# An attention and two-MLP kernel on one core: the first tile's maxima and down-weight residues moved, keys pooled on two engines, and the hand-over to the second MLP reordered

**Profiler page.** One profiled execution on the slowest core, in us unless ns is written; L12 is line 12 of the kernel. 1 busy time (PEld: TensorE's weight loads), 2 busy tenths in 40 slices (PEclk: granted clock), 3 DMA queues, 4 the chain that ended last, 5 costly groups with the idle time before them and its releaser, 6 DMA issues.

```text
span 1298.8 us, 19668 instructions
## 1 busy us (share of the span) xinstructions
PE 1284.1 (99%) x5657; PEld 1054.1 (81%) x5657; DVE 984.5 (76%) x1740; ACT 909.0 (70%) x1574; POOL 412.6 (32%) x319
## 2 busy tenths in 40 slices
PE   7999999999999999999999999999999999999998
PEld 5778888888888888888888888888888888888886
DVE  6897877867778778687787786877867868778765
ACT  5767777777667776777777767777777667776765
POOL 4645224053151340522504315224053151340400
PEclk9999999999999999999999999999999999999999
DMA  9000000001000000000000100001001000000000
GB/s 380 20 17 25 25 8 32 16 16 32 8 24 24 8 32 8 24 24 16 24 24 8 32 8 24 24 8 32 16 16 32 8 24 24 8 24 8 17 17 9
DMA packets 17935, 36.81 MB, mean 28 GB/s; under 512 B 3456, under 2 KB 3584, under 8 KB 17280
## 3 DMA queue, kind: packets, MB, share of 16 engines
q1 hardware_dynamic: 17632, 36.54, 8.5%
q10 hardware_dynamic: 288, 0.07, 0.0%
HBM read 30.22 MB, written 6.39 MB: 28 GB/s over the span
## 4 chain that ended last, share of the span: by engine, by line
PE 97%; DVE 2%; DMA 1%; SPq 0%; ACT 0%; issue 0%; DVEq 0%
PE ps_y L848 14%; PE ps_y L844 14%; PE ps_y L845 14%; PE ps_h L848 13%; PE ps_h L844 13%; PE ps_h L845 13%; PE ps_x L848 2%; PE ps_s L844 2%; PE ps_x L844 2%; PE ps_x L845 2%; PE ps_s L848 2%; PE ps_s L845 2%; DMA down_full<-kvT 1%; PE ps_y L903 0%; SPq L310 0%; DVE running_max L651 0%
## 5 line engine op out<-in xcount | busy, mean ns | idle before, releaser
L737 DVE SCALAR_TENSOR_TENSOR g_lo<-ps_h,g_hi 128x512 fp32r<-128x512 f32 x384 | 262.6, 689 | 189.0 <-ACT g_hi L528 183.7
L380 POOL TENSOR_TENSOR s_sb<-s_sb,max_sb 128x512 f32<-128x512 f32 x138 | 178.4, 1328 | 685.4 <-DMA max_sb<-max_row 685.4
L532 ACT ACTIVATE g_full<-ps_h 128x512 f32<-128x512 f32 x384 | 229.8, 599 | 189.5 <-PE ps_h L848 178.8
L528 ACT ACTIVATE g_hi<-ps_h 128x512 fp32r<-128x512 f32 x384 | 226.3, 596 | 152.3 <-PE ps_h L848 151.8
L848 PE MATMUL ps_y<-g_lo,down_hi 128*128 128x512 f32 x768 | 299.1, 389 | 2.2 <-DVE g_lo L737 2.2
L844 PE MATMUL ps_y<-g_hi,down_hi 128*128 128x512 f32 x768 | 299.0, 389 | 0.0
L845 PE MATMUL ps_y<-g_hi,down_lo 128*128 128x512 f32 x768 | 298.7, 389 | 0.0
L747 DVE TENSOR_TENSOR g_lo<-g_full,g_hi 128x512 fp32r<-128x512 f32 x384 | 264.8, 695 | 42.3 <-ACT g_hi L536 35.7
L848 PEld LDWEIGHTS ps_y<-g_lo,down_hi 128*128 128x128 f32 x768 | 144.2, 188 | 33.2 <-DVE g_lo L737 3.1
L845 PEld LDWEIGHTS ps_y<-g_hi,down_lo 128*128 128x128 f32 x768 | 144.2, 188 | 30.0
L392 POOL TENSOR_TENSOR exp_sum<-exp_sum,s_sb 128x512 f32<-128x512 f32 x92 | 140.1, 1523 | 89.4 <-ACT s_sb L509 88.8
(11 more groups left out here) (172 smaller groups left out, 1717.5 us busy)
## 6 DMA issues: line engine op xcount, KB each, us to landing
inv_sb<-inv_row SPq DMA_DIRECT2D x24, 256.0 KB, 3.1
outT<-out_sb SPq DMA_DIRECT2D x24, 256.0 KB, 2.0
q_raw<-qT SPq DMA_DIRECT2D x23, 256.0 KB, 2.7
max_sb<-max_row SPq DMA_DIRECT2D x23, 256.0 KB, 3.1
w_raw<-kvT SPq DMA_DIRECT2D x4, 512.0 KB, 5.4
kv_raw<-kvT SPq DMA_DIRECT2D x4, 512.0 KB, 11.7
g_full<-kvT SPq DMA_DIRECT2D x2, 512.0 KB, 7.7
down_full<-kvT SPq DMA_DIRECT2D x2, 512.0 KB, 9.4
```

The costliest lines, as they stand in the source:

```text
L380: nc.gpsimd.tensor_tensor(s_sb[:, c, :], s_sb[:, c, :], max_sb[:], ALU.subtract).then_inc(diff_done, 1)
L528: nc.scalar.activation(g_hi[:, f % RING, :], ps_h[:, f % RING, :], ACT.Relu).then_inc(act_done, 1)
L532: nc.scalar.activation(g_full[:, f % RING, :], ps_h[:, f % RING, :], ACT.Gelu_apprx_sigmoid).then_inc(act_done, 1)
L737: nc.vector.scalar_tensor_tensor(g_lo[:, f % RING, :], ps_h[:, f % RING, :], 0.0, f32(g_hi[:, f % RING, :]), ALU.max, ALU.subtract).then_i ...
```

**Timings so far.**

| what | before |
|---|---|
| time, median of 3 | 1300.91 us |
| time of the profiled execution | 1300.55 us |
| its span | 1298.8 us |
| granted TensorE clock | 1.00 of full speed |
| PE (TensorE) busy | 1284.1 us, 99% |
| DVE (VectorE) busy | 984.5 us, 76% |
| ACT (ScalarE) busy | 909.0 us, 70% |
| POOL (GpSimd) busy | 412.6 us, 32% |
| PE share of the chain that ended last | 97% |

**Reference program.**

```python
# attention: 12288 queries, 768 keys after 4x4 mean pooling, C = 128
kv_pool = kv.reshape(B, H // r, r, W // r, r, C).mean(axis=(2, 4))
k = v = kv_pool.reshape(B, -1, C) @ w_sr
s = scale * (q @ k.transpose(0, 2, 1))
a = np.exp(s - s.max(-1, keepdims=True))
a /= a.sum(-1, keepdims=True) + 1e-09
x = (a @ v)
# first MLP, d_ff = 2048
h = x @ w_in
g = np.maximum(h, 0.0) + alpha * np.minimum(h, 0.0)
y = g @ w_out
# second MLP, d_ff = 2048
h = y @ w_in2
out = (h * (1.0 / (1.0 + np.exp(-1.702 * h)))) @ w_out2
```

**Change tried.** In the prologue, kv's last piece is loaded and pooled in two halves; GpSimd sums the windows of the second half of the eleventh piece by four foldings. On TensorE the last keys and values come before the fifth chunk's first scores, and `scores(0, 4)` comes after the transposes; ScalarE's casts of the first up weights are spread differently, the fourth behind the first down cast. The four `first_down_lo` move from VectorE to GpSimd. On VectorE the three `token_max(0, ...)` move from the prologue into the first tile (f = 3, 4, 6), and `first_inverse` from f = 5 to f = 7. In every tile, `divide` multiplies twice out of PSUM (once into `y_hi`, once in place) instead of once into SBUF with a cast, and TensorE does the hi passes of chunks 0 and 1 before their lo passes, in the second MLP of every tile and in the first MLP of the first.

```diff
--- before.py
+++ after.py
@@ -47,6 +47,7 @@
     SCALE = float(C) ** -0.5
     EPS = 1e-09
     KV_CHUNKS = KEYS // KV_KEYS
+    POOLINGS = KV_CHUNKS + 1
     PIECES = FF // PIECE
     assert C == P and KEYS % P == 0 and TOK <= 512 and CH % RING == 0 and LAG < RING and KC == 6
 
@@ -64,9 +65,9 @@
     MAX_AT = (11, 12, 13)
 
     FIRST_EXP_AT = {8: 0, 9: 1, 10: 2, 12: 3, 13: 4, 15: 5}
-    FIRST_SUMS_AT = 5
+    FIRST_SUMS_AT = 7
     DOWN_HI_AT = {0: 1, 2: 2, 3: 3}
-    DOWN_LO_AT = {1: 1, 3: 2, 4: 3}
+    FIRST_MAX_AT = (3, 4, 6)
     W2_HI_AT = {1: (0,), 2: (1,), 4: (2,), 5: (3, 4), 6: (5,), 7: (6, 7)}
     MIX_AT = (6, 7, 8, 9)
     MIX_SPLIT_AT = 11
@@ -117,7 +118,7 @@
         max_sb = sb("max_sb", [P, TOK])
         inv_sb = sb("inv_sb", [P, TOK])
         exp_sum = sb("exp_sum", [P, TOK])
-        y_full = sb("y_full", [P, TOK])
+        q0_raw = sb("q0_raw", [P, TOK])
         a_hi = sb("a_hi", [P, A_RING, TOK], F32R)
         a_lo = sb("a_lo", [P, A_RING, TOK], F32R)
         x_hi = sb("x_hi", [P, TOK], F32R)
@@ -157,7 +158,7 @@
         kv_slots = [buf[:, i * span:(i + 1) * span] for buf in (w_raw[0], w_raw[1], w_in1T_sb, down_full) for i in range(2)]
         kv_slots += [kv_raw[:, i].rearrange("p k w -> p (k w)") for i in range(KV_RING)]
 
-        q0_raw, q0_hi, q0_lo = y_full, y_hi, y_lo
+        q0_hi, q0_lo = y_hi, y_lo
         running_max0, max_row0 = exp_sum, max_sb
         squares = pooled[:, 0:TOK]
 
@@ -182,6 +183,8 @@
         warm_made = sem("warm_made")
         lines_cleared = sem("lines_cleared")
         pooled_made = sem("pooled_made")
+        pool_folded = sem("pool_folded")
+        pool_pooled = sem("pool_pooled")
         kv_mul = sem("kv_mul")
         kv_out = sem("kv_out")
         k_hi_made = sem("k_hi_made")
@@ -242,7 +245,7 @@
         y_hi_made = sem("y_hi_made")
         y_split = sem("y_split")
         w_in = [sem(f"w_in{i}") for i in range(5)]
-        kv_in = [sem(f"kv_in{i}") for i in range(KV_SLOTS)]
+        kv_in = [sem(f"kv_in{i}") for i in range(KV_SLOTS + 1)]
 
         def f32(ap):
             return ap.bitcast(F32)
@@ -271,6 +274,16 @@
         def casts_before(f, on_act):
             return sum((j in CAST_ON_ACT) == on_act for j in range(f))
 
+        def kv_parts(c):
+            if c < KV_CHUNKS - 1:
+                return [slice(0, span)]
+            return [slice(0, span // 2), slice(span // 2, span)]
+
+        FOLDED = KV_CHUNKS - 2
+
+        def dve_parts(c):
+            return [slice(0, span // 2)] if c == FOLDED else kv_parts(c)
+
         block = ctx.enter_context(nc.Block())
 
         @block.sync
@@ -306,8 +319,9 @@
                 sp.dma_start(outT[:, bass.ds(t * TOK, TOK)], out_sb[:]).then_inc(out_stored, DMA)
 
             for c in range(KV_CHUNKS):
-                src = kvT[:, c * span:(c + 1) * span]
-                sp.dma_start(kv_slots[c], src).then_inc(kv_in[c], DMA)
+                for i, part in enumerate(kv_parts(c)):
+                    src = kvT[:, c * span + part.start:c * span + part.stop]
+                    sp.dma_start(kv_slots[c][:, part], src).then_inc(kv_in[c + i], DMA)
                 if c == 1:
                     sp.dma_start(q0_raw[:], qT[:, 0:TOK]).then_inc(q0_in, DMA)
                 if c == 4:
@@ -318,7 +332,8 @@
             sp.dma_start(w_raw[1][:], w_out1).then_inc(w_in[1], DMA)
             sp.wait_ge(pooled_made, 6)
             sp.dma_start(w_in1T_sb, w_in1T).then_inc(w_in[2], DMA)
-            sp.wait_ge(pooled_made, KV_CHUNKS)
+            sp.wait_ge(pooled_made, POOLINGS)
+            sp.wait_ge(pool_pooled, 1)
             sp.dma_start(w_raw2[:, 0:FF], w_in2).then_inc(w_in[3], DMA)
             sp.dma_start(w_raw2[:, FF:2 * FF], w_out2).then_inc(w_in[4], DMA)
             load_queries(2)
@@ -357,6 +372,19 @@
                 nc.gpsimd.tensor_tensor(v_lo[:, c, :], v_full[:, c % 2, :], f32(v_hi[:, c, :]),
                                         ALU.subtract).then_inc(v_lo_made, 1)
 
+            def fold_windows():
+                src = kv_slots[FOLDED][:, span // 2:span].rearrange("p (k w) -> p k w", w=WINDOW)
+                pool.wait_ge(kv_in[FOLDED], DMA)
+                half, step = WINDOW // 2, 0
+                while half > 1:
+                    nc.gpsimd.tensor_tensor(src[:, :, 0:half], src[:, :, 0:half], src[:, :, half:2 * half],
+                                            ALU.add).then_inc(pool_folded, 1)
+                    half, step = half // 2, step + 1
+                    pool.wait_ge(pool_folded, step)
+                keys = slice(FOLDED * KV_KEYS + KV_KEYS // 2, (FOLDED + 1) * KV_KEYS)
+                nc.gpsimd.tensor_tensor(pooled[:, keys].rearrange("p (k o) -> p k o", o=1), src[:, :, 0:1], src[:, :, 1:2],
+                                        ALU.add).then_inc(pool_pooled, 1)
+
             def scale_rows(src, factors, dst, i):
                 chunks = CH // PIECES
                 src, dst = (w[:, piece(i)].rearrange("p (j c) -> p j c", j=chunks) for w in (src, dst))
@@ -398,6 +426,11 @@
             def first_down_weighed(i):
                 pool.wait_ge(down0_scaled, i + 1)
                 scale_rows(w_raw[1], one_less, w_raw[1], i).then_inc(down0_weighed, 1)
+
+            def first_down_lo(i):
+                pool.wait_ge(down0_hi_made, i + 1)
+                nc.gpsimd.tensor_tensor(down_lo[0][:, piece(i)], w_raw[1][:, piece(i)], f32(down_hi[0][:, piece(i)]),
+                                        ALU.subtract).then_inc(down0_lo_made, 1)
 
             def second_down_lo(i):
                 pool.wait_ge(down1_hi_made, i + 1)
@@ -419,6 +452,7 @@
             keys_values_lo(2)
             queries_lo(1)
             keys_values_lo(3)
+            fold_windows()
             keys_values_lo(4)
             keys_values_lo(KC - 1)
             first_up_lo(0)
@@ -428,10 +462,15 @@
             for i in range(PIECES):
                 first_down_alpha(i)
                 first_down_weighed(i)
-                if i >= 1:
+                if 1 <= i < PIECES - 1:
                     first_up_lo(i)
+            first_down_lo(0)
+            first_up_lo(PIECES - 1)
+            first_down_lo(1)
             second_up_lo(0)
+            first_down_lo(2)
             second_up_lo(1)
+            first_down_lo(3)
             subtract_max(0)
             second_up_lo(2)
             second_up_lo(3)
@@ -594,17 +633,18 @@
             keys_values_hi(4)
             scores_to_sbuf(0, 2)
             keys_values_hi(KC - 1)
+            first_up_hi(0)
             scores_to_sbuf(0, 3)
-            first_up_hi(0)
+            first_up_hi(1)
             scores_to_sbuf(0, 4)
-            for i in range(1, PIECES):
-                first_up_hi(i)
+            first_up_hi(2)
             max_to_sbuf()
             scores_to_sbuf(0, KC - 1)
             for c in range(KC):
                 first_exponentials(c)
                 first_exponentials_hi(c)
             first_down_hi(0)
+            first_up_hi(3)
             attended_hi(0)
             for f in range(LAG):
                 relu_hi(0, f)
@@ -727,11 +767,6 @@
                 nc.vector.tensor_tensor(a_lo[:, c % A_RING, :], s_sb[:, c, :], f32(a_hi[:, c % A_RING, :]),
                                         ALU.subtract).then_inc(a_split, 1)
 
-            def first_down_lo(i):
-                dve.wait_ge(down0_hi_made, i + 1)
-                nc.vector.tensor_tensor(down_lo[0][:, piece(i)], w_raw[1][:, piece(i)], f32(down_hi[0][:, piece(i)]),
-                                        ALU.subtract).then_inc(down0_lo_made, 1)
-
             def relu_lo(t, f):
                 dve.wait_ge(act_done, t * UPS + (f + 1))
                 nc.vector.scalar_tensor_tensor(g_lo[:, f % RING, :], ps_h[:, f % RING, :], 0.0,
@@ -754,17 +789,17 @@
             def divide(t):
                 dve.wait_ge(y_complete, t * 2 + 1)
                 dve.wait_ge(inv_in, t * DMA + DMA)
-                nc.vector.tensor_tensor(y_full[:], ps_y1[:], inv_sb[:], ALU.mult).then_inc(y_made, 1)
+                nc.vector.tensor_tensor(y_hi[:], ps_y1[:], inv_sb[:], ALU.mult).then_inc(y_hi_made, 1)
+                dve.wait_ge(y_hi_made, t + 1)
+                nc.vector.tensor_tensor(ps_y1[:], ps_y1[:], inv_sb[:], ALU.mult).then_inc(y_made, 1)
                 dve.wait_ge(y_made, t + 1)
-                nc.vector.tensor_copy(y_hi[:], y_full[:]).then_inc(y_hi_made, 1)
-                dve.wait_ge(y_hi_made, t + 1)
-                nc.vector.tensor_tensor(y_lo[:], y_full[:], f32(y_hi[:]), ALU.subtract).then_inc(y_split, 1)
+                nc.vector.tensor_tensor(y_lo[:], ps_y1[:], f32(y_hi[:]), ALU.subtract).then_inc(y_split, 1)
 
             def tile(t, attend, score):
                 for f in range(LAG, CH):
                     relu_lo(t, f)
-                    if first(t) and f in DOWN_LO_AT:
-                        first_down_lo(DOWN_LO_AT[f])
+                    if first(t) and f in FIRST_MAX_AT:
```

(61 more changed lines are left out.)

**Forecast.** TensorE was taken to bound the kernel, with gains only in the first 75 us and the last tile: 2.2 + 1.1 + 0.2 + 0.8 + 0.3 = 4.6 us off 1300.9, giving 1296.3 us, 8 in 10 between 1295.3 and 1298.1 us.

**Outcome.** The kernel needs nearly the same time, 0.22% more.

The changed kernel takes 1303.75 us, the median of 17 runs (1302.99 to 1304.51), against 1300.91 us before: a ratio of 1.0022, with a 95% interval of 1.0015 to 1.0029. It is slower by 2.8 us, where 4.6 us less were forecast. The profiled execution took 1303.38 us, with a span of 1301.6 us.

The account below looks back on a forecast made before the run.

Parts of the forecast that it names:

- would start hardly earlier while TensorE is 3 to 4 us ahead: First tile: tile 1's subtraction on GpSimd, at 53.18 us after waiting 7.35 us for the maxima, would start hardly earlier.
- several microseconds of slack: First tile: ScalarE stalls before its exponentials, but several microseconds remain before TensorE reads them.
- The prediction's case for the other side: First tile: GpSimd's extra down_lo and late maxima stall ScalarE; TensorE waits some 5 us; 1301.5 us; slower overall 0.03.
- The 2.2 us of waits for g_lo: First tile: TensorE's 2.2 us wait for the ReLU's g_lo all comes back once maxima and down_lo leave VectorE's queue.
- The prologue's 0.8 us: Prologue: last keys taken before the fifth chunk's scores bring maximum, exponentials and x_hi forward by about 0.8 us.
- 0.3 us at the first up passes: After the prologue: the first up passes save some 0.3 us more.
- The hand-over's 1.1 us in the first tile: Hand-over to the second MLP, first tile: reading PSUM and four hi passes ahead free about 1.1 us of waits.
- 0.2 us in the last: Hand-over, last tile: y_hi comes earlier, y_lo later than before, leaving only some 0.2 us of gain.

**Why the prediction was wrong.**

**The main cause.** The change moved the last three steps of the maximum over tile 1's scores from VectorE's prologue into the first tile. The maximum was stored 2.08 us later, its way through DRAM took 1.4 us longer, and GpSimd's subtraction, which the exponentials and the attention products wait for, started at 56.66 instead of 53.18 us. TensorE came to the first attention product at 57.7 us and waited there for 2.6 us. With that move alone taken back the kernel took 1301.0 instead of 1303.75 us. With it made in the kernel before (and the inverse of the softmax sums behind it), that took 1306.15 instead of 1300.9 us; its traced execution had lost 1.7 us ahead of the move, at half the clock, but its two executions with a mean granted clock of 0.999 still took 1305.44 and 1305.59 us. So the move costs 2.75 us in the changed kernel. The other 4.6 us that were forecast and didn't come are the terms below: with the maximum put back the changed kernel is as fast as the one before and no faster.

**The step that failed.** The prediction saw that the subtraction "would start hardly earlier while TensorE is 3 to 4 us ahead", and put that away with "several microseconds of slack". It took the start to stay about where it was, and it started 3.48 us later. The slack was never set against the rest: TensorE 2.6 us early (the first of the mix products at 47.09 instead of 49.65 us) and the subtraction 3.5 us late meet 6 us closer than before, and the first attention product had less room than that. Two rows of the kernel before show the room, VectorE's first a_lo of tile 1 and TensorE's first attention product:

```profile
55.82 1.69 DVE L727 TENSOR_TENSOR a_lo<-s_sb,a_hi 128x512 fp32r<-128x512 f32 x1 [0.78 <-ACT a_hi L516]
...
60.15 0.39 PE L844 MATMUL ps_x<-a_hi,v_hi 128*128 128x512 f32 x1
```

The cast of a_hi that releases a_lo was done by 55.8 us, 4.4 us ahead of the product, and a_lo at 57.5 us, 3.1 us ahead of the pass that reads it (60.61 us). The prediction's case for the other side named this mechanism, a late maximum that holds ScalarE up until TensorE waits, and put its end at 1301.5 us. That lies within 0.2% of the time before; the measured time is 0.22% above it, and for more than 0.2% slower there was a chance of 3%, far too little for a path whose length had not been added up.

**The 2.2 us of waits for g_lo.** This term, the largest of the forecast, brought nothing in the end. The waits did go, to 0.3 us. But VectorE's queue makes both g_lo and the maximum. Before, TensorE waited there for g_lo; after, g_lo came in time because the maximum stood behind it, and TensorE waited for what follows from the maximum instead. With the maximum early again, the waits for g_lo were 3.7 us, longer than before, although the four down_lo had left the queue. With those four back on VectorE too they were 2.4 us. So no order tried here has both, a g_lo in time and an early maximum.

**The four down_lo given to GpSimd.** These are residues, what the fp32r cast of the first down weights leaves over. The prediction counted VectorE's queue as shortened by them. With the maximum early, putting them back on VectorE brought the time from 1301.0 to 1300.12 us: the move costs 0.9 us. The intervals of the two ratios overlap (0.9991 to 1.0010 and 0.9986 to 1.0004), but the executions with a mean granted clock of 1.000 don't: 1299.70 to 1299.95 us with the four on VectorE, and 1300.79 to 1301.14 us, once 1301.99 us, with them on GpSimd. GpSimd's residues read and write SBUF while VectorE's maxima do, and two of those took 3.47 us with the down_lo on GpSimd and 1.48 us with them back on VectorE. The Trainium skill's page "SBUF — State Buffer", section "SBUF: two separate sides", says that a VectorE instruction with two SBUF inputs, where GpSimd's reads SBUF too, or in a two-port mode, shares a pair of ports with GpSimd that one of them holds for its whole instruction; these rows, 3.47 against 1.48 us, agree.

**The prologue's 0.8 us, and 0.3 us at the first up passes.** Right as a local size in the changed kernel's trace: TensorE's first up starts at 38.23 instead of 39.00 us. In five more kernels with this prologue it starts at 38.04 to 38.73 us, so the gain in one traced execution is 0.3 to 1.0 us. From the first up pass to the first down pass it took 2.84 instead of 3.03 us, a gain of 0.2 us where 0.3 us were forecast. In the end the prologue and the new orders of passes together, with the other two moves taken back, are worth 0.7 us (1300.12 against 1300.8 us), with an interval of the ratio, 0.9986 to 1.0004, that still includes no change. Five of its executions had a mean granted clock of 1.000, and they took 1299.70 to 1299.95 us, about 1 us less than before.

**The hand-over's 1.1 us in the first tile and 0.2 us in the last.** From the first up pass of the second MLP to the third chunk it took 1.36 instead of 2.61 us, so the local gain was there. Then g_lo of the first chunks came late, and TensorE waited 0.88 and 0.46 us for it: GpSimd's sums still ran, and VectorE's subtractions out of SBUF took 1.7 us each. Measured alone, with the maximum early, the new hand-over brings 0.5 us (1301.0 against 1301.47 us). In the last tile, from the last pass of the first MLP to the last pass of all, it is 23.50 instead of 23.60 us: 0.1 us. In the loop it costs nothing to speak of: the 19 tiles from the third store of the maximum on took 52.45 us each, against 52.44 us, 0.2 us in all.

**The clock.** After the gap the granted clock was 0.50 (1.2 GHz) in all of 62 to 65 us. When TensorE was kept busy through the gap with products that nobody reads, the clock stayed at 1.00, and the kernel still took 1303.53 us. So the clock follows from the gap and isn't the main cause; what TensorE gained with it (1.1 us at the start of the second MLP) was gone by that MLP's last chunk, in a stretch where VectorE was busy for 15.6 of 16 us. That VectorE took it back is argued from this share and wasn't tested. Two of the changed kernel's 17 executions had a mean granted clock of 1.000, and they took 1302.99 and 1303.08 us. By these numbers the clock is worth 0.2 to 0.7 us of the slowdown.

**The sum.** From 1300.8 us: 0.7 us less for prologue and hand-over, 0.9 us more for down_lo on GpSimd, 2.75 us more for the late maximum, which makes 1303.75 us. Each term is the difference between the medians of two kernels, and each kernel differs from the next by one step, so the terms add up by themselves.

**What to carry to other kernels.**

Before a step is moved out of a busy queue, follow its result to the engine that sets the time, and add up that path with the new start of both ends: how much later the result comes, and how much earlier it is asked for. A wait removed upstream is worth nothing if the same queue's other product is what the next stage waits for. Work given to GpSimd was not off VectorE's hands here, where both go to SBUF: the long operations of the one stood in front of the short ones of the other. And before two traces are compared behind an edit, compare them ahead of it: one execution here had lost 1.7 us where the code was the same.

**What the runs showed of the hardware.**

- Tiny VectorE operations suffered most from GpSimd. Three copies of 32x16 elements took 3.15 us while GpSimd ran its residues of 1.27 us back to back, and 0.56 us while GpSimd was idle. VectorE's subtractions of g_lo, which read PSUM, kept their 0.65 to 0.69 us in the same stretches.
- A store of 2 KB took twice its time wherever an instruction packet fell into it. With the store issued at 50.80 us in the changed kernel, one packet of the instruction queue (0.02 MB) fell into its time and it landed after 2.73 us; with the maximum early, no such packet was in its window and it landed after 1.3 us. The DMA view of the changed kernel from 50.8 to 53.5 us, and then of the kernel with the maximum early from 49.4 to 50.7 us:

```profile
DMA packets 33, 0.02 MB, mean 7 GB/s; under 512 B 32, under 2 KB 32, under 8 KB 32
q8 instruction: 1, 0.02, 2.3%
max_row<-row_max SPq DMA_DIRECT2D x1, 2.0 KB, 2.7
```
```profile
DMA packets 32, 0.00 MB, mean 2 GB/s; under 512 B 32, under 2 KB 32, under 8 KB 32
max_row<-row_max SPq DMA_DIRECT2D x1, 2.0 KB, 1.3
```

  In the two other kernels with the late maximum the next DMA was issued 2.54 and 2.74 us after the store, with one such packet in each window; in the kernel before and in the four with the early maximum it was 1.33 to 1.35 us. The Trainium skill's page "Runtime: NRT & Kernel Launch", section "Instruction fetch mechanics", has the instructions fetched in 16 KiB blocks through a DMA queue; the 0.02 MB of the packet here fit that. That the packet itself held the store up is read from its being there each time, and was not tried by moving it.
- TensorE's granted clock fell to half after gaps of 1.6 and 1.0 us close together at the first attention product, and it didn't in the run with the maximum early, where it had waited 2.0, 0.8 and 0.9 us some 2 us apart. In the prologue nearly the same waits ended both ways: after a wait of 1.72 us the clock stayed at 1.00 in the trace of the kernel before, and after one of 1.93 us, with the same code in another execution, it was 0.50 from 13 to 18 us, and the first up pass came 1.7 us later. Which trait makes the difference stays open.
